# Squared-ReLU attention and a gated MLP in float32: one ring for all pieces, and who splits them

**Profiler page.** The page is one execution under the profiler, slowest core; times in us unless marked ns, Lnnn a source line. Parts: engine busy times, 40 slices in busy tenths (PEclk is TensorE's granted clock), DMA queues, the critical chain, the costliest instruction groups (busy, mean ns, idle before and its releaser), DMA issues.

```text
span 1640.4 us, 37636 instructions
## 1 busy us (share of the span) xinstructions
PE 1604.3 (98%) x15588; PEld 1562.4 (95%) x15588; DVE 1386.6 (85%) x1825; ACT 1173.2 (72%) x2010; POOL 156.2 (10%) x106
## 2 busy tenths in 40 slices
PE   7899999999999999999999999999999999999996
PEld 6799999998999999999999999999999999999995
DVE  6588888899888888889988888888988888888875
ACT  7576777688677766778776677777877776767765
POOL 6200000024000000004300000000410000000000
PEclk9899999999999999999999999999999999999998
DMA  4100000122000000012100000001200000000000
GB/s 137 56 19 13 18 29 20 32 68 71 13 18 30 28 15 19 29 38 71 52 29 13 18 30 12 19 29 55 74 33 30 13 27 21 30 12 18 24 12 23
DMA packets 26426, 53.16 MB, mean 32 GB/s; under 512 B 2704, under 2 KB 13456, under 8 KB 26256
## 3 DMA queue, kind: packets, MB, share of 16 engines
q1 hardware_dynamic: 26256, 50.76, 9.6%
HBM read 37.89 MB, written 12.85 MB: 31 GB/s over the span
## 4 chain that ended last, share of the span: by engine, by line
PE 86%; DVE 9%; ACT 2%; issue 1%; DMA 1%; POOL 1%; ACTq 0%; SPq 0%; DVEq 0%
PE ps_av L325 45%; PE ps_h L347 15%; PE ps_y L368 14%; PE ps_s L306 12%; DVE g_sb L645 2%; DVE g_sb L653 2%; DVE attn L615 2%; DVE attn_lo L622 2%; DVE g_lo L665 1%; PE ps_y L398 1%; DVE g_sb L659 1%; DMA w_raw<-w_all 1%; ACT attn_hi L481 0%; ACT attn L472 0%; POOL w_lo L752 0%
## 5 line engine op out<-in xcount | busy, mean ns | idle before, releaser
L472 ACT ACTIVATE attn<-ps_s 128x448 f32<-128x448 f32 x700 | 344.4, 543 | 414.5 <-PE ps_s L306 414.2
L325 PE MATMUL ps_av<-attn_lo,v_hi 64*128 64x448 f32 x2744 | 623.3, 363 | 1.9 <-DVE x_sb L630 1.4
L325 PE MATMUL ps_av<-attn_hi,v_hi 64*128 64x448 f32 x2744 | 620.6, 362 | 0.0
L325 PE MATMUL ps_av<-attn_hi,v_lo 64*128 64x448 f32 x2744 | 619.6, 361 | 0.0
L615 DVE SCALAR_TENSOR_TENSOR attn<-ps_s,attn 128x448 f32<-128x448 f32 x700 | 405.0, 618 | 171.2 <-ACT attn L472 168.7
L622 DVE TENSOR_TENSOR attn_lo<-attn,attn_hi 128x896 fp32r<-128x896 f32 (+1 forms) x364 | 387.9, 1066 | 54.5 <-ACT attn_hi L481 30.6
L325 PEld LDWEIGHTS ps_av<-attn_lo,v_hi 64*128 64x128 f32 x2744 | 352.3, 185 | 11.9 <-issue 2.6
L325 PEld LDWEIGHTS ps_av<-attn_hi,v_hi 64*128 64x128 f32 x2744 | 353.7, 185 | 4.4
L325 PEld LDWEIGHTS ps_av<-attn_hi,v_lo 64*128 64x128 f32 x2744 | 353.5, 185 | 4.7
L481 ACT ACTIVATE attn_hi<-attn 128x896 fp32r<-128x896 f32 (+1 forms) x364 | 336.7, 925 | 0.0
L306 PE MATMUL ps_s<-z_mv,z_hi 64*128 64x448 f32 x1400 | 313.2, 366 | 19.6 <-DVE attn L615 14.1
(11 more groups left out here) (49 smaller groups left out, 1869.1 us busy)
## 6 DMA issues: line engine op xcount, KB each, us to landing
u_sb<-u_win SPq DMA_DIRECT2D x28, 448.0 KB, 3.3
raw<-v_all SPq DMA_DIRECT2D x48, 256.0 KB, 2.7
out<-y_sb SPq DMA_DIRECT2D x24, 448.0 KB, 3.4
z_raw<-z_win SPq DMA_DIRECT2D x28, 224.0 KB, 3.5
raw<-z_all SPq DMA_DIRECT2D x12, 256.0 KB, 2.8
w_raw<-w_all SPq DMA_DIRECT2D x8, 256.0 KB, 2.9
out<-y_sb SPq DMA_DIRECT2D x4, 450.0 KB, 2.5
raw<-v_all SPq DMA_DIRECT2D x4, 128.0 KB, 2.0
```

The lines of the kernel that those rows point to most:

```text
L325: done = mm(ps_av[:, c, 0:BLOCK], v[rows, j * MODEL + c * P:j * MODEL + (c + 1) * P], a[rows, 2 * slot(n, p) + e, :], start=p == 0 and not ...
L472: act.activation(attn[:, slot(n, p), e, :], ps_s[:, e, 0:BLOCK], ACT.Relu, scale=1.0 / SEQ / SEQ).then_inc(relu_ready, 1)
```

**Starting point.**

| what | value |
|---|---|
| median of 3 runs | 1643.11 us |
| profiled execution, its own time | 1642.19 us |
| its span in the trace | 1640.4 us |
| PE busy | 1604.3 us (98%), 15588 matmuls |
| DVE busy | 1386.6 us (85%) |
| ACT busy | 1173.2 us (72%) |
| POOL busy | 156.2 us (10%), 106 instructions |
| mean granted clock | 0.994 |

**Task.**

```python
scores = (1 / S) * z @ z.T
x = u * (maximum(scores, 0) ** 2 @ v)
h = maximum(x @ w_in, 0)
gate = sigmoid(conv_w[0] * h[s-1] + conv_w[1] * h[s] + conv_w[2] * h[s+1])   # along the sequence
y = (h * gate) @ w_out
```

**Patch.** The ring `raw` has 6 slots in place of 4 and takes the weights as well; w_raw and its semaphores go. FIRST_AT gives for each of the 25 pieces of batch 0 the step (counted on from block 0 into block 1) at whose end ACT rounds it: v k in step k−2, the first four weight pieces in steps 3, 5, 7 and 9, the others in 13, 15, 17 and 19. LATER_AT does it for the 17 pieces of a later batch, steps 1 to 20 counted from the start of the closing block, so that seven are rounded in the new batch's first block. These pieces are split by DVE, one step after their rounding; windows are rounded in step 3 in place of 6 and split by DVE at the end of step 4. POOL splits only the pieces of batch 0, but for the first. The first up projection waits for the four pieces of w_in, a down projection of block 0 for its own piece of w_out. SP's order in a closing block: 6 loads, u, window, 4 loads, the store, 6 loads, and the last piece in the next block.

The core of the diff (the declarations of w_raw and its semaphores, which go, are left out):

```diff
@@ -31,12 +31,12 @@
 RAW = 512
-RING = 4
+RING = 6
...
 WPIECES = (CM * FF + FT * MODEL) // RAW
-WRING = 2
+WIN = CM * FF // RAW
@@ -48,31 +48,34 @@
-def free_after(kind, k):
-    return max(z_pairs(k)[-1] - AHEAD, 0) if kind == "z" else k
-def needed_at(kind, k):
-    return max(z_pairs(k)[0] - AHEAD, -1) if kind == "z" else k
-KINDS = [("z", k) for k in range(ZPIECES)] + [("v", k) for k in range(PAIRS)]
-FIRST = sorted(KINDS, key=lambda piece: (needed_at(*piece), piece[0] == "v"))
-LATER = sorted(KINDS, key=lambda piece: (free_after(*piece), piece[0] == "v"))
-NP = len(KINDS)
-ROUND_AT = {g: max(0, (g - 4) // 2) for g in range(4, NP)}
-W_AT = {k: 7 + k // 2 for k in range(WPIECES)}
+FIRST_AT = {("z", 0): -1, ("v", 0): -1, ("z", 1): -1, ("v", 1): -1,
+            ("v", 2): 0, ("v", 3): 1, ("v", 4): 2, ("z", 2): 2, ("v", 5): 3, ("w", 0): 3, ("v", 6): 4, ("v", 7): 5,
+            ("w", 1): 5, ("v", 8): 6, ("z", 3): 6, ("v", 9): 7, ("w", 2): 7, ("v", 10): 8, ("v", 11): 9, ("w", 3): 9,
+            ("v", 12): 10, ("w", 4): 13, ("w", 5): 15, ("w", 6): 17, ("w", 7): 19}
+LATER_AT = {("z", 0): 1, ("v", 0): 2, ("v", 1): 3, ("v", 2): 4, ("z", 1): 5, ("v", 3): 6, ("v", 4): 7, ("v", 5): 8,
+            ("z", 2): 9, ("v", 6): 10, ("v", 7): 14, ("z", 3): 15, ("v", 8): 15, ("v", 9): 17, ("v", 10): 18,
+            ("v", 11): 19, ("v", 12): 20}
+FIRST, LATER = list(FIRST_AT), list(LATER_AT)
+NF, NL = len(FIRST), len(LATER)
+BEFORE_STORE = RING + 4
+ACROSS = NL - 1
...
+def place_at(b, g):
+    return NF + (b - 1) * NL + g if b else g
 def place(b, kind, k):
-    return b * NP + order_of(b).index((kind, k))
+    return place_at(b, order_of(b).index((kind, k)))
 def piece_columns(kind, k):
+    if kind == "w":
+        return RAW
@@ -88,7 +91,7 @@
 LONGEST = 21
-WINDOW_AT = 6
+WINDOW_AT = 3
@@ -227,6 +226,15 @@
+        def first_due(n, p):
+            return [g for g, piece in enumerate(FIRST) if n * PAIRS + p == FIRST_AT[piece]]
+        def later_due(n, p):
+            return [(b, g) for b in range(1, BATCHES) for g, piece in enumerate(LATER)
+                    if (n - b * PER_BATCH + 1) * PAIRS + p == LATER_AT[piece]]
@@ -234,13 +242,13 @@
-                at = b * NP + g
+                at = place_at(b, g)
...
                 cols = piece_columns(kind, k)
-                src = z_all if kind == "z" else v_all
-                sp.dma_start(raw[:, at % RING, 0:cols], src[b, :, k * RAW:k * RAW + cols]
+                src = w_all if kind == "w" else z_all[b] if kind == "z" else v_all[b]
+                sp.dma_start(raw[:, at % RING, 0:cols], src[:, k * RAW:k * RAW + cols]
@@ -257,28 +265,28 @@
                     sp.dma_start(z_raw[:, :], z_win[n + 1]).then_inc(z_loaded, 16)
+                if n > 0 and n % PER_BATCH == 0:
+                    for g in range(ACROSS, NL):
+                        load_piece(b, g)
+                if n > 1 and not more:
+                    store(n - 2)
                 if more:
-                    for g in range(RING, NP):
+                    for g in range(RING, BEFORE_STORE):
                         load_piece(b + 1, g)
-                if n > 1:
                     store(n - 2)
+                    for g in range(BEFORE_STORE, ACROSS):
+                        load_piece(b + 1, g)
...
             sp.dma_start(z_raw[:, :], z_win[0]).then_inc(z_loaded, 16)
-            for g in range(NP):
+            for g in range(NF):
                 load_piece(0, g)
-                if g == RING:
+                if g == RING - 1:
...
                     load_block(0)
-            for k in range(WPIECES):
-                if k >= WRING:
-                    sp.wait_ge(w_split, k - WRING + 1)
-                sp.dma_start(w_raw[:, k % WRING, :], w_all[:, k * RAW:(k + 1) * RAW]
-                             ).then_inc(w_loaded[k % WRING], 16)
@@ -334,7 +342,7 @@
                     if F == 0:
-                        pe.wait_ge(w_split, WPIECES)
+                        pe.wait_ge(piece_split, place(0, "w", WIN - 1) + 1)
@@ -360,6 +368,8 @@
                         pe.wait_ge(y_ready, m)
+                    if m == 0:
+                        pe.wait_ge(piece_split, place(0, "w", WIN + F) + 1)
@@ -454,14 +464,9 @@
                     act.wait_ge(attn_used, 2 * (n * PAIRS + k) + 2)
-                dst = z_hi if kind == "z" else v_hi
+                dst = {"z": z_hi, "v": v_hi, "w": w_hi}[kind]
...
-            def round_weights(k):
-                act.wait_ge(w_loaded[k % WRING], 16 * (k // WRING + 1))
-                act.activation(w_hi[:, k * RAW:(k + 1) * RAW], w_raw[:, k % WRING, :], ACT.Copy
-                               ).then_inc(w_rounded, 1)
@@ -559,18 +564,10 @@
                     split_window(n + 1)
-                if n == 0:
-                    for g in range(4, NP):
-                        if ROUND_AT[g] == p:
-                            round_piece(0, g)
-                    for k in range(WPIECES):
-                        if W_AT[k] == p:
-                            round_weights(k)
-                if closes(n) and n + 1 < BLOCKS:
-                    for g, piece in enumerate(LATER):
-                        if free_after(*piece) == p:
-                            round_piece(batch_of(n) + 1, g)
+                for g in first_due(n, p):
+                    round_piece(0, g)
+                for b, g in later_due(n, p):
+                    round_piece(b, g)
@@ -676,6 +673,24 @@
+            def split_window(n):
+                dve.wait_ge(z_rounded, n + 1)
+                dve.tensor_tensor(z_mv[:, n % 2, 1, :], z_raw[:, :], z_mv[:, n % 2, 0, :].bitcast(F32), ALU.subtract
+                                  ).then_inc(z_split, 1)
+            def split_piece(b, g):
+                at = place_at(b, g)
+                kind, k = order_of(b)[g]
+                cols = piece_columns(kind, k)
+                dve.wait_ge(piece_rounded, at + 1)
+                if at == NF:
+                    dve.wait_ge(piece_split, NF)
+                hi, lo = (z_hi, z_lo) if kind == "z" else (v_hi, v_lo)
+                dve.tensor_tensor(lo[:, k * RAW:k * RAW + cols], raw[:, at % RING, 0:cols],
+                                  hi[:, k * RAW:k * RAW + cols].bitcast(F32), ALU.subtract).then_inc(piece_split, 1)
@@ -686,17 +701,18 @@
                 feed(n, p)
+                if p == WINDOW_AT + 1 and n + 1 < BLOCKS:
+                    split_window(n + 1)
+                q = n * PAIRS + p - 1
+                for b, g in later_due(q // PAIRS, q % PAIRS):
+                    split_piece(b, g)
...
-            dve.wait_ge(z_rounded, 1)
-            dve.tensor_tensor(z_mv[:, 0, 1, :], z_raw[:, :], z_mv[:, 0, 0, :].bitcast(F32), ALU.subtract
-                              ).then_inc(z_split, 1)
-            dve.wait_ge(piece_rounded, 1)
-            dve.tensor_tensor(z_lo[:, 0:RAW], raw[:, 0, :], z_hi[:, 0:RAW].bitcast(F32), ALU.subtract
-                              ).then_inc(piece_split, 1)
+            split_window(0)
+            split_piece(0, 0)
@@ -722,46 +738,19 @@
         def _(pool):
-            def split_window(n):
-                pool.wait_ge(z_rounded, n + 1)
-                pool.tensor_tensor(z_mv[:, n % 2, 1, :], z_raw[:, :], z_mv[:, n % 2, 0, :].bitcast(F32), ALU.subtract
-                                   ).then_inc(z_split, 1)
-            def split_piece(b, g):
-                at = b * NP + g
-                kind, k = order_of(b)[g]
+            def split_piece(g):
+                kind, k = FIRST[g]
                 cols = piece_columns(kind, k)
-                pool.wait_ge(piece_rounded, at + 1)
-                if at == 1:
+                pool.wait_ge(piece_rounded, g + 1)
+                if g == 1:
                     pool.wait_ge(piece_split, 1)
-                hi, lo = (z_hi, z_lo) if kind == "z" else (v_hi, v_lo)
-                pool.tensor_tensor(lo[:, k * RAW:k * RAW + cols], raw[:, at % RING, 0:cols],
+                hi, lo = {"z": (z_hi, z_lo), "v": (v_hi, v_lo), "w": (w_hi, w_lo)}[kind]
+                pool.tensor_tensor(lo[:, k * RAW:k * RAW + cols], raw[:, g % RING, 0:cols],
...
-            early = [g for g in range(1, NP) if g < 4 or ROUND_AT[g] < WINDOW_AT]
-            for g in early:
-                split_piece(0, g)
-            pool.wait_ge(z_split, 1)
-            split_window(1)
-            for g in range(1 + len(early), NP):
-                split_piece(0, g)
-            for k in range(WPIECES):
-                pool.wait_ge(w_rounded, k + 1)
-                pool.tensor_tensor(w_lo[:, k * RAW:(k + 1) * RAW], w_raw[:, k % WRING, :],
-                                   w_hi[:, k * RAW:(k + 1) * RAW].bitcast(F32), ALU.subtract).then_inc(w_split, 1)
-            for n in range(1, BLOCKS - 1):
-                if not closes(n):
-                    split_window(n + 1)
-                    continue
-                early = [g for g, piece in enumerate(LATER) if free_after(*piece) < WINDOW_AT]
-                for g in early:
```

(10 more changed lines are left out.)

**Estimate beforehand.** The prediction took TensorE as the bound, with only its waits to be won: 7.2 (block 0) + 2.3 (clock) + 5.5 (batch changes) = 15.0 us off 1642.19, or 1628.1 as a median; given as 1628.0, range 1622.5 to 1634.

**Effect.** The edit saved 0.95% of the run time.

The changed kernel has a median of 1627.49 us over 4 runs (1625.84 to 1628.01), the kernel before 1642.71 over 4. The ratio is 0.9905, with a 95% interval of 0.9888 to 0.9922: 15 us less. The forecast was 1628.0, in a range of 1622.5 to 1634. The profiled execution took 1625.84 us, the fastest of the four, with a span of 1624.1.

A forecast was written before the change was run, and what follows sets the result against it.

The forecast's parts named there:

- The bound: Steady blocks: TensorE is busy for all 56.60 us at full clock, so moving the window to DVE gains 0.
- Block 0: First batch: 8.2 us won by removing ACT's weight waits, 1.0 given back to late v pieces, net 7.2 us.
- L630 follows: End of block 0: product with u directly behind the last attend at 51.7 us, block 1's attend 1.3 us later.
- The stalls of just-in-time pieces: Block 0: attend waits 0.1 to 0.2 us in some ten steps; 1.0 us in all, bounds 0 and 3.5.
- The clock: Block 1, 61.50 to 66.60 us: full rate instead of half, without the 2 us idle before; 2.3 us won.
- Rival A: First batch half repaired: v pieces cost 3.5 us, not 1, and idle lowers block 1's clock; 1633 us, chance 0.15.
- Batch changes: Three batch changes: each costs 1.05 us instead of 2.9 with pieces split on DVE; 5.5 us won.
- the lag: Closing block: DVE runs 1.17 us late at the product with u (L630), so attend waits 0.96 us.
- Rival B: Batch changes gain nothing, DVE's lag still costing 2.9 us each; 1633.5 us, chance 0.12.
- D: Slower than before: DVE becomes the bound, windows and pieces unhidden at 44 us; 1669 us, chance 0.03.
- C: All hidden: no lag at the product with u and no stall of attend; 1624 us, chance 0.15.
- E: ACT's queue waits for a ring load elsewhere, block 0 stays, only 5.5 us won; 1637.5 us, chance 0.04.

The follow-up runs named there:

- e2: The changed kernel with windows split by POOL instead of DVE, still rounded in step 3: span 1629.2 us against 1624.1.
- e11: The changed kernel with v 6 later, batch 0's v pieces earlier, and block 0's step 11 attn round and split first: median 1623.66 us against 1628.81.
- e7: The changed kernel with batch 0's v pieces rounded a step earlier and w_in pieces in steps 4, 7, 9, 11: span 1625.4 us.
- e5: The kernel before the change, with three slots of w_raw in place of two: span 1635.1 us, 5.3 below that kernel.
- e4: The changed kernel with batch 0's pieces rounded two a step through the ring of six: attend of block 1 at 56.95 us against 56.68.
- e6: The changed kernel with v 6 of later batches rounded in step 13 instead of 10: batch changes 113.28 us each, span 1624.0 us.
- e8: The changed kernel with one extra 448-column DVE subtraction at the end of step 11 of every block: span 1631.1 us, 7.0 more.
- e1: The changed kernel with later batches' pieces split by POOL at the same steps, windows still on DVE: span 1625.8 us.
- e3: The changed kernel with all 17 pieces of a later batch rounded in the closing block, split by DVE: span 1629.1 us.
- e10: The changed kernel with one extra 448-column DVE subtraction at the end of step 4 of every block: span 1624.5 us.

**Why the prediction was right, and where it was off.**

**The bound** was read rightly: steady blocks are 56.60 us before and after, with DVE 0.3 us lighter, and e2 confirms that the window is worth nothing there.

**Block 0** was over-priced, 7.2 for 4.8, and the sign that was named for it, attend of block 1 at 53 to 55 us, did not come (56.68). Two terms failed. "L630 follows" the last attend: it starts 1.1 us behind its end, behind step 11's split, which waits for ACT; the trace of before has the same 1.1 us in steady blocks (the last attend of block 5 ends at 339.37, L630 starts at 340.50), where TensorE has other work meanwhile. e11 took that out of the way, and with e7's part attend came 2.1 us earlier. The stalls of just-in-time pieces, window included, were put at 1.0 us in all; to the scores of step 9 alone block 0 lost 1.8, of which 0.2 is a later start, and in steps 10 and 11 another 0.6. The waits of the weight loads for v_lo are 2.7 us, seven of up to 0.5 where 0.1 to 0.2 were expected; and in steps 4 and 5 DVE is stretched beside POOL as well, the window to 1.71 us and the split behind it to 2.01. The mechanism, ACT held up by loads of a two-slot ring, stands: e5 gives 4.0 of the 4.8 us by a third slot alone. What was credited to the new order as a whole belongs to the slots: its spread weights gain about as much as its late v pieces lose (e4, e7).

**The clock** did as forecast in the profiled execution, 2.3 us. It is no certainty: ahead of attend of block 1 TensorE is idle for 1.5 us in most of these kernels, and the clock fell to 0.50 behind it in e2, e6 (1.5 us) and e8 (2.0), and not in the changed kernel's two traces, e1, e3, e7 and e10 (1.5) nor in e4 (2.5). The length of the idle does not decide it alone. Where it fell, block 1 from attend on took 51.8 to 52.3 us in place of 50.2. Rival A's second half thus holds in some executions, at 1.6 us and not the 2.3 that it was given.

**Batch changes** were under-priced, 5.5 for 7.3. The place was right: no wait in steps 2 to 10, then a late product with u. The size was off in the lag. In a steady block the product with u starts 0.48 us behind the last scores and attend 1.97 behind them; in the closing block these are 1.23 and 2.52 (PE and DVE, the end of block 5 and of block 6):

```profile
332.83 0.36 PE L314 MATMUL ps_s<-z_mv,z_hi 64*128 64x448 f32 x1
333.31 1.15 DVE L627 TENSOR_TENSOR x_sb<-ps_av,u_sb 128x448 f32<-128x448 f32 x2
334.80 0.36 PE L333 MATMUL ps_av<-attn_lo,v_hi 64*128 64x448 f32 x1
...
389.44 0.37 PE L314 MATMUL ps_s<-z_mv,z_hi 64*128 64x448 f32 x1
390.67 1.14 DVE L627 TENSOR_TENSOR x_sb<-ps_av,u_sb 128x448 f32<-128x448 f32 x2
391.96 0.47 PE L333 MATMUL ps_av<-attn_lo,v_hi 64*128 64x448 f32 x2 [0.16 <-DVE x_sb L627]
```

The scores are on time, the product is 0.76 late (57.36 us behind the one before, not 56.60), and attend 0.55. So the lag is 0.76 and not 1.17, the 0.2 us to spare were right, and a part of attend's 0.55 is made up behind it, as in e8: the change loses 0.47. The lag is smaller because the gaps of about 0.1 us ahead of a split, left out for most steps, are idle time that a lagging DVE uses up too: from step 11's product to its split it is 1.06 us in the closing block (388.01 to 389.07) and 1.27 in the earlier trace rows, 0.21 won back where 0.11 was counted. The bracket of 0.16 us understates the wait: pairs of matmuls start every 0.20 us though each is shown as 0.36 long, and this one starts 0.53 behind the one before it.

The stress on POOL's stretching of DVE was too strong: e3 and e1 show that where the work stands counted for as much. Taps take 1.28 a pair where POOL is gone, and 2.31 in e1 beside it; and of two operations that meet, one is stretched by 1.0 to 1.1 us and the other hardly (e1's rows). The rule of the Trainium skill on the shared port pair (SBUF — State Buffer, "Who interferes with whom"), that the one which comes first keeps it for the whole instruction, agrees with the rows in kind. But it says nothing of the path, and e1 lost only 0.8 us a change by it where DVE had room.

**Sum.** Two errors of 2.4 and 1.8 us of opposite sign nearly cancelled, and that is luck; the tail gave 2.0 that was no part of the sum: without it the profiled execution would be at 1627.8. Rival A's first half came in part (just-in-time pieces cost more than 1 us, not 3.5). Rival B (changes gain nothing) and D (DVE the bound) are refuted for this kernel, C (all hidden) by the late attends and E by block 0; e8 shows that D's mechanism exists, at 0.18 us per block for 0.54.

**What to carry to other kernels.**

A stream that rounds or splits in program order pays for a load wait with everything queued behind it: count the slots first, one more slot gave 4 to 5 us here. Idle time of an engine is only worth what lies ahead of the instruction that somebody waits for; test a place by putting one dummy instruction there, as e8 and e10 do. And when two edits are made together, try each alone, since each may do most of the work.

**What the runs showed of the hardware.**

The tail has the same 142 matmuls in both kernels, and yet takes 45.5 to 48.8 us over all runs, in two executions of the same changed kernel 45.6 and 48.8 (the windows of both, from the last product with u):

```profile
1578.40:1624.10 45.70, 30.29 (x142) 24.74 (x138) 26.61 (x34) 23.64 (x36) 0.00 (x0) 0.95 0.05 21
```

```profile
1578.20:1627.00 48.80, 34.14 (x142) 28.26 (x138) 26.62 (x34) 23.74 (x36) 0.00 (x0) 0.86 0.05 19
```

Only TensorE's time differs: the granted clock is 0.95 in one and 0.86 in the other, so the share of the tail at half rate differs from one execution to the next. This kernel has some 3 us of spread from that alone, more than most of the edits above are worth.
